# An attention, expert and feed-forward kernel: the order of GpSimd's subtractions and reductions, and the place of the Sinkhorn rounds

## What was changed

GpSimd makes all eight pieces of expert 0 first, then the maximum, then the eight column sums. ScalarE casts the four down pieces of expert 0 before the first relu tile, and the exponential moves behind its relu tile 5. VectorE negates the maximum behind relu tile 4 of chunk 0, does six Sinkhorn rounds between the relu tiles of chunk 0 and those of chunk 1, one more behind each of the first two relu tiles of chunk 1, and moves the outputs of chunk 0 into `acc` after the relu tiles of chunk 1. `logitT` lies at another place in SBUF, since the down weights are now written earlier.

```diff
--- before.py
+++ after.py
@@ -19,6 +19,8 @@
 NEG = -1.0e9
 AHEAD = 3
 SINK_ROUNDS = 8
+MAX_AT = 5
+ROUNDS_BETWEEN = 6
 EPS = 1e-9
 GELU_RATE = 1.702
 FLT_MAX = 3.0e38
@@ -129,16 +131,15 @@
         full.close()
         att.close()
 
-        route = ExitStack()
-        logitT = sb(route, "logitT", [2 * E, T])
-        route.close()
-
         moe = ExitStack()
         down_hi = sb(moe, "down_hi", [P, FT, HD], F32R)
         down_lo = sb(moe, "down_lo", [P, FT, HD], F32R)
         hid_hi = sb(moe, "hid_hi", [P, FT, BANK], F32R)
         hid_lo = sb(moe, "hid_lo", [P, FT, BANK], F32R)
         acc = sb(moe, "acc", [P, TT, HD])
+        route = ExitStack()
+        logitT = sb(route, "logitT", [2 * E, T])
+        route.close()
         sig = sb(moe, "sig", [P, 2, BANK])
         act_out = sb(moe, "act_out", [P, 2, BANK])
         moe.close()
@@ -334,12 +335,10 @@
                 pool.partition_all_reduce(dst, src, P, op).then_inc(s_all, 1)
 
             split_rest(0, 0)
+            split_rest(0, 1)
             across(lmax[:, :], lmax_part[:, :], RMAX, 3)
             for r in range(SINK_ROUNDS):
-
                 across(col_sum[:, :], col_part[:, :], RADD, 4 + 8 * r + 5)
-                if r < PIECES:
-                    split_piece(0, 1, r)
             with pool.Fori(1, NX) as e:
                 split_rest(e, 0)
                 split_rest(e, 1)
@@ -430,14 +429,19 @@
                     for f in range(FT):
                         relu_round(e * GH + c * FT, f)
                         if c == 0 and f % 2 == 0:
-                            if f == 0 and (not isinstance(e, int) or e):
+                            if f == 0:
                                 act.wait_ge(s_y, e * GY)
                             split_round(e, 1, f // 2)
 
-            act.wait_ge(s_sink, 4)
-            nc.scalar.activation(prob[:, :, :], prob[:, :, :], ACT.Exp, bias=neg_lmax[:, 0:1])\
-                .then_inc(s_sexp, 1)
-            expert(0)
+            for j in range(PIECES):
+                split_round(0, 1, j)
+            for c in range(CH):
+                for f in range(FT):
+                    relu_round(c * FT, f)
+                    if c == 0 and f == MAX_AT:
+                        act.wait_ge(s_sink, 4)
+                        nc.scalar.activation(prob[:, :, :], prob[:, :, :], ACT.Exp, bias=neg_lmax[:, 0:1])\
+                            .then_inc(s_sexp, 1)
             with act.Fori(1, E) as e:
                 act.wait_ge(s_hmm, e * GH)
                 for j in range(PIECES):
@@ -738,9 +742,10 @@
                                          op=ALU.add))
             dve.sem_inc(s_yev, HB)
             link(nc.vector.tensor_reduce(lmax_part[:, :], prob[:, :, :], AX.XY, ALU.max))
-            dve.wait_ge(s_all, 1)
-            link(nc.vector.tensor_scalar(neg_lmax[:, :], lmax[:, :], -1.0, None, ALU.mult))
-            dve.wait_ge(s_sexp, 1)
+
+            def negate_max():
+                dve.wait_ge(s_all, 1)
+                link(nc.vector.tensor_scalar(neg_lmax[:, :], lmax[:, :], -1.0, None, ALU.mult))
 
             def sink_rows():
 
@@ -775,18 +780,24 @@
                     nc.vector.tensor_scalar(acc[:, c * SUB + t, :], bank[HB + t][:, :],
                                             prob[:, c * SUB + t, 0:1], None, ALU.mult).then_inc(s_yev, 1)
 
-            for c in range(CH):
+            for f in range(FT):
+                relu_rest(0, f)
+                if f == MAX_AT - 1:
+                    negate_max()
+            dve.wait_ge(s_sexp, 1)
+            for r in range(ROUNDS_BETWEEN):
+                sink_rows()
+                sink_cols(r)
+            for f in range(FT):
+                relu_rest(FT, f)
+                if f < SINK_ROUNDS - ROUNDS_BETWEEN:
+                    sink_rows()
+                    sink_cols(ROUNDS_BETWEEN + f)
+            for c in range(2):
+                first_outputs(c)
+            for c in range(2, CH):
                 for f in range(FT):
                     relu_rest(c * FT, f)
-                    if c == 0 and f % 2 == 0:
-                        sink_rows()
-                    elif c == 0:
-                        sink_cols(f // 2)
-                if c == 0:
-
-                    for r in range(FT // 2, SINK_ROUNDS):
-                        sink_rows()
-                        sink_cols(r)
                 first_outputs(c)
 
             with dve.Fori(1, E) as e:
```

## The computation

```python
def _moe_ref(x, w_gate, w1, w2):
    logits = x @ w_gate                     # x: 1536 x 512, 8 experts
    logits = logits - logits.max()
    P = np.exp(logits)
    for _ in range(8):
        P /= P.sum(1, keepdims=True) + 1e-09
        P /= P.sum(0, keepdims=True) + 1e-09
        P *= N / E
    out = np.zeros((N, D), dtype=np.float32)
    for e in range(E):
        h = np.maximum(x @ w1[e], 0.0)      # w1[e]: 512 x 1024
        ye = h @ w2[e]
        out += P[:, e:e + 1] * ye
    return out
# before it: softmax attention (2 x 8 heads, 768 x 64, local band and global keys)
# after it: h = x @ w_in; (h * sigmoid(1.702 * h)) @ w_out, 2048 wide
```

## Where the time went without the edit

| what | value |
|---|---|
| median of 3 runs | 1493.68 us (1491.47 to 1495.24) |
| span of the profiled execution | 1491.0 us |
| TensorE (PE) busy | 1429.3 us, 96% of the span |
| VectorE (DVE) busy | 400.6 us, 27% |
| ScalarE (ACT) busy | 328.1 us, 22% |
| GpSimd (POOL) busy | 242.6 us, 16% |
| idle of PE before line 1015 (first matmul of a down piece), put down to `down_lo` of POOL, line 325 | 36.1 us |
| the chain that ended last | PE 93%, issue 4%, DVE 2%, POOL 1% |

### One profiled run, no edit

The page is one execution under the profiler, slowest core; times in us unless marked ns, Lnnn a source line. Parts: engine busy times, 40 slices in busy tenths (PEclk is TensorE's granted clock), DMA queues, the critical chain, the costliest instruction groups (busy, mean ns, idle before and its releaser), DMA issues.

```text
span 1491.0 us, 18043 instructions
## 1 busy us (share of the span) xinstructions
PE 1429.3 (96%) x6676; PEld 1194.6 (80%) x6676; DVE 400.6 (27%) x803; ACT 328.1 (22%) x616; POOL 242.6 (16%) x123
## 2 busy tenths in 40 slices
PE   6998369999999999999999999999999999999999
PEld 5996258888888888888888888888888888888887
DVE  8773131222111122211112221111222133333222
ACT  4673001221021122102112210211221033232111
POOL 5343110220031022003102200310220022003000
PEclk9999679999999999999999999999999999999999
DMA  7321100110021011002101100210110011001000
GB/s 255 105 94 58 43 14 0 56 56 0 0 70 42 0 56 56 0 0 70 42 0 56 57 0 0 70 42 0 55 57 0 0 57 57 0 0 56 28 28 28
DMA packets 23415, 60.06 MB, mean 40 GB/s; under 512 B 2656, under 2 KB 9824, under 8 KB 22368
## 3 DMA queue, kind: packets, MB, share of 16 engines
q1 hardware_dynamic: 23392, 59.80, 12.0%
HBM read 56.64 MB, written 3.15 MB: 40 GB/s over the span
## 4 chain that ended last, share of the span: by engine, by line
PE 93%; issue 4%; DVE 2%; POOL 1%; ACT 0%; DMA 0%; ACTq 0%; POOLq 0%; DVEq 0%
PE bank L1015 15%; PE bank L1016 15%; PE bank L1017 15%; PE bank L1002 14%; PE bank L1003 14%; PE bank L1004 14%; PE bank L919 2%; PE bank L904 1%; POOL down_lo L325 1%; PE bank L885 1%; PE bank L880 0%; PE bank L881 0%; PE bank L882 0%; DVE bias L608 0%; PE bank L864 0%
## 5 line engine op out<-in xcount | busy, mean ns | idle before, releaser
L1015 PE MATMUL bank<-down_hi,hid_hi 128*128 128x512 f32 x960 | 375.9, 392 | 36.1 <-POOL down_lo L325 36.1
L1002 PE MATMUL bank<-xT_hi,up_hi 128*128 x960 | 374.4, 390 | 1.7 <-DVE xT_lo L808 1.6
L1016 PE MATMUL bank<-down_lo,hid_hi 128*128 128x512 f32 x960 | 375.2, 391 | 0.0
L1017 PE MATMUL bank<-down_hi,hid_lo 128*128 128x512 f32 x960 | 375.1, 391 | 0.0
L1003 PE MATMUL bank<-xT_lo,up_hi 128*128 x960 | 374.0, 390 | 0.0
L1004 PE MATMUL bank<-xT_hi,up_lo 128*128 x960 | 374.0, 390 | 0.0
L426 ACT ACTIVATE hid_hi<-bank 128x512 fp32r<-128x512 f32 x192 | 114.8, 598 | 890.9 <-PE bank L1004 890.9
L1015 PEld LDWEIGHTS bank<-down_hi,hid_hi 128*128 128x128 f32 x960 | 181.2, 189 | 75.7 <-POOL down_lo L325 38.0
L767 DVE SCALAR_TENSOR_TENSOR hid_lo<-bank,hid_hi 128x512 fp32r<-128x512 f32 x192 | 132.8, 692 | 387.6 <-ACT hid_hi L426 387.4
L325 POOL TENSOR_TENSOR up_lo<-raw,up_hi 128x1024 fp32r<-128x1024 f32 x40 | 94.7, 2406 | 788.8 <-ACT up_hi L355 788.8
L1002 PEld LDWEIGHTS bank<-xT_hi,up_hi 128*128 128x128 f32 x960 | 180.6, 188 | 39.6 <-issue 2.0
(11 more groups left out here) (100 smaller groups left out, 623.6 us busy)
## 6 DMA issues: line engine op xcount, KB each, us to landing
raw<-w_up SPq DMA_DIRECT2D x40, 512.0 KB, 3.3
raw<-w_down SPq DMA_DIRECT2D x40, 512.0 KB, 3.3
k_sb<-k_band SPq DMA_DIRECT2D x4, 1024.0 KB, 8.2
v_sb<-v_band SPq DMA_DIRECT2D x4, 1024.0 KB, 11.0
y<-acc SPq DMA_DIRECT2D x12, 256.0 KB, 2.0
q_sb<-qT SPq DMA_DIRECT2D x8, 256.0 KB, 5.9
q_sb<-qT SPq DMA_DIRECT2D x8, 128.0 KB, 2.9
k_sb<-k_band SPq DMA_DIRECT2D x2, 512.0 KB, 7.6
```

The costliest lines, as they stand in the source:

```text
L1002: pe.matmul(bank[f % HB][:, :], hi, x_hi, start=(k == 0), stop=False)
L1015: pe.matmul(dst, hid_hi[:, f, cols], down_hi[:, f, :], start=(f == 0), stop=False)
L1016: pe.matmul(dst, hid_hi[:, f, cols], down_lo[:, f, :], start=False, stop=False)
L1017: last = pe.matmul(dst, hid_lo[:, f, cols], down_hi[:, f, :], start=False, stop=(f == FT - 1))
```

## Forecast, written ahead of the run

GpSimd was taken to bound the kernel where the change acts. From 1493.7 us, 41.7 of waits and half clock came off, 2.2 for a new wait and 0.3 for the clock went on: 1454.5 us, range 1450.5 to 1458.5.

## On the chip

Run time went down by 2.5%.

The changed kernel takes 1455.18 us (median of 4 runs, 1452.7 to 1456.75), the kernel before 1492.58 us (median of 4, 1490.38 to 1495.24). The ratio is 0.9745, with a 95% interval of 0.9728 to 0.9761, so the change saves 2.5%, about 37.4 us. The forecast was 1454.5 us with a range of 1450.5 to 1458.5.

What follows compares the result with a forecast made beforehand.

Steps and rivals of the forecast that it cites:

- removed part: TensorE before chunk 1: waits for expert 0's low down weights and half-clock matmuls after them, 41.7 us, would go.
- the stretch: TensorE from chunk 0's last up matmuls (154.96 us) to chunk 1 (218.42): 63.5 us, of which the output stage needs 21.8.
- The VectorE rounds: Six rounds between the chunks' relu tiles, 2.73 us each, to 172.9, cost TensorE nothing; two left catch up within chunk 1.
- The new wait: TensorE's outputs of chunk 1 wait for a relu, a rest and a move of chunk 0's outputs: some 2.2 us.
- the clock's term: After the wait before chunk 1's outputs: 0.3 us added, though a clock falling there would cost about 2 us.
- counter-case: GpSimd's reductions each pay 7 us without subtractions between: six rounds of 9.7 us, about 1495 us; chance of slower 0.01.

## Review

### Why the prediction was right

**The main cause.** GpSimd has 5.9 to 7.4 us of idle time wherever it changes between a subtraction and a reduction over the partitions and the data are ready, and no such time between two of a kind. In the kernel before, expert 0's down pieces stood between the column sums, and TensorE waited 36.1 us for them; the changed kernel makes them first, and the wait is gone. Three runs show it from different sides. With the old order put back on GpSimd alone, the kernel took 1515.3 us, with 54.0 us of waits for the low parts (more than the kernel before, since VectorE's rounds, and with them the column sums, start 16.4 us later). With GpSimd's new order, and VectorE's rounds and moves back in their old places, it took 1453.48 us. And the kernel before with those four subtractions on VectorE, so that GpSimd's reductions had nothing between them, took 1451.18 us. That it is the change of kind, and not the reductions (0.40 us each), shows in a single piece too: put back behind the first column sum, it held TensorE for 8.54 us, and the kernel took 1464.7 us.

**The size of the removed part.** The prediction had 41.7 us: the stretch from the end of the up tiles of the first 512 tokens (chunk 0) to the next chunk, 63.5 us, less an output stage at the full clock, 21.8. Measured: the stage took 21.76 us and chunk 1 started 41.5 us earlier. Of these, 36.1 us were the three waits, and the rest the matmuls behind each wait, which ran at half the clock. Taking the difference of two points in TensorE's timeline, and not the sum of its waits, caught both parts.

**The VectorE rounds were said to cost nothing.** The forecast let six Sinkhorn rounds run between the relu tiles of two chunks. They took 2.72 us each from 156.6 and ended at 172.9, as forecast, 7.7 us before the first relu tile of chunk 1 could start on VectorE at 180.5. Their place brings no time by itself. It matters for one thing: the late maximum. With the exponential and the rounds back in their old places, TensorE waited 2.03 us for a bank.

**The new wait was seen.** The prediction had 2.2 us before chunk 1's outputs, from the last relu tile and the move of a bank; the trace shows 2.15. The term that was too small is the one for the clock after it: 0.3 us, set against a fall that the prediction priced at about 2 us. In the profiled execution the clock did fall, for nine matmuls and 1.65 us. Of five profiled executions with this wait, in four variants of the kernel, three had such a fall (about 1.7 us each) and two had none, which makes about 1.0 us in the mean.

**How near the number came, and what of it was luck.** The forecast saving was 39.2 us (1493.7 less 1454.5), the measured one 37.4. Of the 1.8 us between them, 1.35 are the clock's term by the profiled execution (1.65 for 0.3) and 0.2 the stretch (41.5 for 41.7). The time still came within 0.7 us, because the kernel before measured 1492.58 us over four runs, 1.1 us less than the 1493.7 over three from which the sum started. The changed kernel's runs themselves lie over 4 us apart, so a hit within 0.7 us is luck, while a hit within the range follows from the mechanism.

**What the new wait is worth.** The wait can be avoided: with all eight rounds and the moves put between the chunks the kernel took 1450.41 us, beside 1455.16 for the unaltered one on the same chip; with only the four moves put between the relu tiles of chunk 1 it took 1451.23. The traces account for 2.15 us of this, the wait, and for 1.65 more where the clock fell behind it.

**The way to a slower kernel.** The prediction's counter-case was that each reduction pays 7 us though no subtraction stands between. The trace has 2.32 us between column sums, all of it a wait for VectorE, and the counter-case is out. A kernel slower than before was one edit away, though: the new places of the rounds with the old GpSimd order are 22.5 us slower than the kernel before. The two halves of the change are not independent.

### What to carry to other kernels

Group GpSimd's work by kind, and see which item another engine waits for: a subtraction behind one reduction held TensorE for 8.54 us, while two more changes of kind placed where nobody waited cost nothing (1453.46 us). Read a removable stall as the distance between two points of the bounding engine's timeline less the work between them, since the half clock behind each wait belongs to it. When work is moved out of a buffer later than before, look at who writes that buffer next: with those four moves put between the relu tiles instead of behind them, the median fell by 3.9 us, of which the wait had 2.15.

### What was not expected of the hardware

**A change of kind can be paid while GpSimd waits.** After the last column sum the next subtraction is the first up piece of expert 1. It starts at 248.06 us with 61.72 us of idle before it, put down to ScalarE's cast; the three casts from 246.93 take 2.94 us, so the first ended at about 247.9. Had the 7 us begun only then, the subtraction would have started at about 255. So the cost shows only where the data are ready before the change is done. ScalarE's timeline of the changed kernel, to be set beside the POOL row at 248.06 above:

```profile
246.93 2.94 ACT L354 CAST up_hi<-raw 128x1024 fp32r<-128x1024 f32 x3
```

What GpSimd does in the 7 us the profile does not show; it calls them "issue". The Trainium skill, GPSIMD Engine Reference, section Terminology, says that some GpSimd kernels come in libraries which are brought into its instruction memory at run time. That would fit a cost which goes with the kind of operation, but no run here shows it, and it was not tried.

**The same wait may or may not cost clock.** The same kernel had the same 2.15 us wait in two executions. In the first, shown under the result, the matmuls behind it fell to 0.427 us from start to start, against 0.227 at the full clock. In the second, they went on at 0.23. PE's timeline of the second:

```profile
197.44 0.49 PE L1026 MATMUL bank<-down_hi,hid_hi 128*128 128x512 f32 x1 [2.15 <-DVE acc L780]
197.77 0.40 PE L1027 MATMUL bank<-down_lo,hid_hi 128*128 128x512 f32 x1
198.00 0.39 PE L1028 MATMUL bank<-down_hi,hid_lo 128*128 128x512 f32 x1
```

With the maximum put first, and with one piece put back, the clock fell at this wait too, in the latter only after five matmuls at the full clock; with the old GpSimd order it did not.

**Where two executions of one kernel differ.** The first execution had a span of 1453.5 us, the second one of 1448.3. The start of chunk 0 and of its output stage, first in the one and then in the other:

```profile
130.40 0.79 PE L1013 MATMUL bank<-xT_hi,up_hi 128*128 x1
155.16 0.39 PE L1026 MATMUL bank<-down_hi,hid_hi 128*128 128x512 f32 x1
```

```profile
127.79 0.79 PE L1013 MATMUL bank<-xT_hi,up_hi 128*128 x1
151.61 0.39 PE L1026 MATMUL bank<-down_hi,hid_hi 128*128 128x512 f32 x1
```

The second was 2.61 us ahead before chunk 0 began, won 0.94 us more in the up tiles (24.76 us in the first, 23.82 in the second), and 1.65 us at the wait: together the 5.2 us between the spans. The last two parts are the clock's: chunk 0 began with 14 matmuls at half the clock in the first execution and with nine in the second. Of the 2.61 us, 2.57 were there by 71 us (a subtraction of GpSimd starts at 71.42 in the first and at 68.85 in the second), and their cause is not worked out; the granted clock from 15 to 30 us differed, 0.77 and then 0.89. The window's row has the span, the busy time of PE, PEld, DVE, ACT and POOL, the granted clock, the DMA share and GB/s:

```profile
15.00:30.00 15.00, 11.11 (x63) 9.99 (x62) 14.07 (x30) 6.52 (x21) 7.20 (x3) 0.77 1.06 338
```

```profile
15.00:30.00 15.00, 11.14 (x75) 10.24 (x74) 14.74 (x41) 8.31 (x25) 8.28 (x4) 0.89 1.05 364
```

So at least 2.6 us of these 5.2 are the clock's; two traces are too few to say it of the whole scatter of 1450.15 to 1456.61 us. The Trainium skill, TensorE: Matmul & The Clock Gate, Part 1, says that the clock is set by a window which runs freely and does not start with the kernel, so that the point of the change varies. The traces fit that, one wait of 2.15 us with and without a fall, but none of them shows the window.
